# Delta-rule attention and two expert layers on one core: inputs laid out by chunk, a compact image of the inverses, and logits behind the key transposes

## The diff under test

Before the launch the inputs are laid out anew: keys and values by chunk with tokens in the partitions, queries by chunk and already transposed (dimensions in the partitions, padded to 64 with zeros), beta, gate weights and noise as their tiles hold them. Each tile is then one DMA; the query transposes on TensorE, their copies on ScalarE and the qin tiles are gone, and the gate weights, noise and beta are loaded at the start. The solver writes its blocks and their transposes into one tile F, stored by one DMA; eight DMAs read blocks from there into the diagonal blocks of tile inv, whose other parts VectorE zeroes once. On TensorE the key-query products move up to where the query transposes were, the output transposes move ahead of the coupling product, and the logits behind the key transposes of the next round, into another bank. The zeroing of the tail of expert_out is spread over the rounds. The output's batch order in the tiles changes with the layout.

```diff
-        qin = [sb(f"qin{i}", [P, H, BP, C]) for i in range(2)]
-        qT = [sb(f"qT{i}", [P, H, P]) for i in range(2)]
+        qT = [sb(f"qT{i}", [P, H, P]) for i in range(3)]
-        TT = [sb(f"TT{i}", [P, U, C]) for i in range(2)]
-        TN = [sb(f"TN{i}", [P, U, C]) for i in range(2)]
+        inv = [sb(f"inv{i}", [P, U, 2, C]) for i in range(2)]
+        TT = [t[:, :, 0, :] for t in inv]
+        TN = [t[:, :, 1, :] for t in inv]
-        fs = [sb(f"fs{i}", [P, BK, BK]) for i in range(2)]
-        fsn = [sb(f"fsn{i}", [P, BK, BK]) for i in range(2)]
+        F = [sb(f"F{i}", [P, 2, BK, 2 * BK]) for i in range(2)]
...
         @block.sync
-            def load(src, dst, c, done):
-                for bp in range(BP):
-                    for half in range(2):
-                        sp.dma_start(dst(bp, rows(half)),
-                                     src[2 * bp + half, :, c * C:(c + 1) * C, :].rearrange("h s d -> s h d")).then_inc(done, 16)
+            def load_k(x):
+                sp.dma_start(kin[x % 2][:, :, :], k[x]).then_inc(k_in[x % 2], 16)
+            def load_v(x):
+                sp.dma_start(vin[x % 2][:, :, :], v[x]).then_inc(v_in[x % 2], 16)
+            def load_q(x):
+                sp.dma_start(qT[x % 3][:, :, :], q[x]).then_inc(q_in[x % 3], 16)
...
+            def inverse_out(x):
+                sp.dma_start(img_i, F[x % 2][:, :, :, :].rearrange("p m t s -> p (m t s)")).then_inc(inv_out, 16)
+            def inverse_blocks_in(x):
+                for blk in range(NBK):
                     for half in range(2):
+                        at = C * half + BK * blk
+                        wide = 2 * BK if blk % 2 == 0 else BK
+                        sp.dma_start(inv[x % 2][at:at + BK, :, :, BK * blk:BK * blk + wide].rearrange("t u m s -> t (u m) s"),
+                                     bass.AP(img_i.tensor, (2 * blk + half) * U * 4 * BK * BK,
+                                             [[2 * BK, BK], [2 * BK * BK, 2 * U], [1, wide]])).then_inc(inv_in[x % 2], 16)
             load_k(0)
             load_k(1)
-            sp.wait_ge(made, 8)
+            sp.dma_start(bs[:, :, :], beta).then_inc(beta_in, 16)
             load_q(0)
             load_v(0)
+            load_q(1)
+            load_v(1)
+            load_q(2)
+            sp.dma_start(rt["wgn"][:, :, :], gate).then_inc(gate_in, 16)
+            sp.dma_start(rt["nz"][:, :, :], noise).then_inc(noise_in, 16)
             for c in range(FIRST, NCH):
+                x, y = c + 3, c + 2
+                if there(y):
+                    wait(sp, solved, y + 1)
...
+                    inverse_out(y)
+                    if c >= 0:
+                        sp.wait_ge(x0_mm, BP * (c + 1))
+                    sp.wait_ge(inv_out, 16 * (y + 1))
+                    inverse_blocks_in(y)
...
-                if there(c + 2):
-                    x = c + 2
-                    sp.wait_ge(solved, x + 1)
...
-                    for blk in range(NBK):
-                        sp.dma_start(diagonal(img_t, blk), fs[x % 2][solver_rows(blk), :, :]).then_inc(t_out, 16)
-                        sp.dma_start(diagonal(img_n, blk), fsn[x % 2][solver_rows(blk), :, :]).then_inc(t_out, 16)
...
-                    load_image(TT[x % 2], img_t, t_in[x % 2])
-                    load_image(TN[x % 2], img_n, t_in[x % 2])
+                    gram_blocks_in(x)
...
-                if c == 3:
-                    sp.wait_ge(zero_made, 2)
-                    sp.dma_start(ys[TAIL[0]:TAIL[1], :].rearrange("(r p) d -> p r d", p=P),
-                                 zero[:, :].unsqueeze(1).to_broadcast([P, (TAIL[1] - TAIL[0]) // P, DM])).then_inc(tail_cleared, 16)
-                if c == 0:
-                    for j in range(JD):
-                        sp.dma_start(rt["wgn"][:, j, 0:E], w_gate[j * P:(j + 1) * P, :]).then_inc(gate_in, 16)
-                        sp.dma_start(rt["wgn"][:, j, E:2 * E], w_noise[j * P:(j + 1) * P, :]).then_inc(gate_in, 16)
...
+                if c >= 0:
+                    for n in range(TAILS):
+                        at = TAIL[0] + P * (TAILS * c + n)
+                        if at < TAIL[1]:
+                            sp.wait_ge(zero_made, 1)
+                            sp.dma_start(ys[at:at + P, :], zero[:, :]).then_inc(tail_cleared, 16)
...
         @block.gpsimd
-            for blk in range(NBK):
-                for half in range(2):
-                    for bp in range(BP):
-                        at = 2 * U * blk + U * half + H * bp
-                        pool.dma_start(bs[at:at + H, :, :],
-                                       beta[2 * bp + half].rearrange("h (c b t) -> b h c t", b=NBK, t=BK)[blk]).then_inc(beta_in, 16)
...
         @block.tensor
             for c in range(FIRST, NCH):
                 if c >= 1:
                     k_state(c)
-                    turn_y(c - 1)
                 if there(c + 3):
                     turn_k(c + 3)
+                if c >= 1:
+                    logits(c - 1)
                 if c >= 0:
                     solve_first(c)
...
-                if c >= 1:
-                    logits(c - 1)
                 if c < 0 and there(c + 2):
-                    turn_q(c + 2)
                     k_q(c + 2)
                 if there(c + 1):
                     merge_gram(c + 1)
                 if c >= 0 and there(c + 2):
-                    turn_q(c + 2)
+                    k_q(c + 2)
                 if there(c + 1):
                     merge_left(c + 1)
-                if c >= 0 and there(c + 2):
-                    k_q(c + 2)
+                if 0 <= c < NCH - 1:
+                    turn_y(c)
                 if there(c + 1):
                     couple(c + 1)
...
+def laid_out(inputs):
+    q = np.zeros((NCH, BP, C, H, A, C), inputs["q"].dtype)
+    q[:, :, 0:D] = inputs["q"].reshape(A, BP, H, NCH, C, D).transpose(3, 1, 5, 2, 0, 4)
...
```

More of the change, by code:

```diff
@@ L113, in slots_of, with attention @@
     return nc.vector.tensor_copy(dst[:, lo:hi], r["slotf"][:, lo:hi])
-def attention(nc, q, k, v, beta, w_gate, w_noise, noise, img_k, img_t, img_n, xs, ys, xall, ident, rt, region_rows):
-    B, H, S, D = q.shape
-    N, E = noise.shape
+def attention(nc, dims_of, q, k, v, beta, gate, noise, img_k, img_i, xs, ys, xall, ident, rt, region_rows):
+    B, H, S, D, E = dims_of
+    N = B * S
     DM = H * D
@@ L143, in attention @@
         XB, YB, TB, GB = (0, 2, 4, 6)
-        kin = [sb(f"kin{i}", [P, BP, H, D]) for i in range(2)]
-        vin = [sb(f"vin{i}", [P, BP, H, D]) for i in range(2)]
-        qin = [sb(f"qin{i}", [P, H, BP, C]) for i in range(2)]
+        kin = [sb(f"kin{i}", [P, U, D]) for i in range(2)]
+        vin = [sb(f"vin{i}", [P, U, D]) for i in range(2)]
         kn = [sb(f"kn{i}", [P, H, BP, C]) for i in range(4)]
         kT = [sb(f"kT{i}", [P, H, P]) for i in range(3)]
-        qT = [sb(f"qT{i}", [P, H, P]) for i in range(2)]
+        qT = [sb(f"qT{i}", [P, H, P]) for i in range(3)]
         KK = [sb(f"KK{i}", [P, U, C]) for i in range(3)]
         PT = [sb(f"PT{i}", [P, U, C]) for i in range(2)]
-        TT = [sb(f"TT{i}", [P, U, C]) for i in range(2)]
-        TN = [sb(f"TN{i}", [P, U, C]) for i in range(2)]
+        inv = [sb(f"inv{i}", [P, U, 2, C]) for i in range(2)]
+        TT = [t[:, :, 0, :] for t in inv]
+        TN = [t[:, :, 1, :] for t in inv]
         G16 = sb("G16", [P, U, C // 2])
@@ L177, in attention @@
         TAIL = (2 * N, ys.shape[0])
+        TAILS = -(-(TAIL[1] - TAIL[0]) // (P * NCH))
         gx = sb("gx", [P, BP, DM])
@@ L186, in attention @@
         v_in = [sem(f"v_in{i}") for i in range(2)]
-        q_in = [sem(f"q_in{i}") for i in range(2)]
+        q_in = [sem(f"q_in{i}") for i in range(3)]
         beta_in = sem("beta_in")
@@ L190, in attention @@
         noise_in = sem("noise_in")
-        image_zeroed = sem("image_zeroed")
-        kk_out = sem("kk_out")
         diag_in = [sem(f"diag_in{i}") for i in range(2)]
-        t_out = sem("t_out")
-        t_in = [sem(f"t_in{i}") for i in range(2)]
+        inv_in = [sem(f"inv_in{i}") for i in range(2)]
         made = sem("made")
@@ L198, in attention @@
         zero_made = sem("zero_made")
+        kk_out = sem("kk_out")
+        inv_out = sem("inv_out")
+        blocks_zeroed = sem("blocks_zeroed")
         consts = sem("consts")
@@ L268, in _ @@
         def _(sp):
-            def load(src, dst, c, done):
-                for bp in range(BP):
-                    for half in range(2):
-                        sp.dma_start(dst(bp, rows(half)),
-                                     src[2 * bp + half, :, c * C:(c + 1) * C, :].rearrange("h s d -> s h d")).then_inc(done, 16)
[L275 to L290, removed]
-                for half in range(2):
-                    sp.dma_start(img[:, U * C * half:U * C * (half + 1)], src[rows(half), :, :].rearrange("p u t -> p (u t)")
-                                 ).then_inc(done, 16)
@@ L295, in load_image @@
```

(229 more changed lines are left out.)

3 lines of the change are left out of this document (removed).

## What the kernel has to compute

```python
def _attn_ref(q, k, v, beta):            # 4 batches, 8 heads, 768 tokens, 48 dims
    k_n = k / (np.linalg.norm(k, axis=-1, keepdims=True) + 1e-06)
    for t in range(S):
        kt, vt, bt = (k_n[:, :, t], v[:, :, t], beta[:, :, t, None])
        y[:, :, t] = np.einsum('bhd,bhde->bhe', q[:, :, t], state)
        v_old = np.einsum('bhde,bhd->bhe', state, kt)
        state = state + bt[:, :, :, None] * np.einsum('bhd,bhe->bhde', kt, vt - v_old)

def _moe_ref(x, w_gate, w_noise, noise, w1, w2):      # 3072 tokens, 384 wide, 8 experts, top 2
    noisy_logits = x @ w_gate + np.log1p(np.exp(x @ w_noise)) * noise
    top2 = np.argpartition(-noisy_logits, 2, axis=1)[:, :2]
    ...                                               # weights: softmax of the two
    out[mask] += top2_w[mask, k, None] * (np.maximum(x[mask] @ w1[e], 0.0) @ w2[e])

def _moe2_ref(x, w_in, w_out):
    h = x @ w_in
    return (h * np.clip(h + 3.0, 0.0, 6.0) / 6.0) @ w_out
```

## Baseline

| | |
|---|---|
| median of three runs | 1435.44 us (1431.58 to 1439.48) |
| the profiled execution's own time | 1437.74 us |
| span of the profile | 1436.0 us |
| TensorE matmuls busy | 1291.2 us, 90% |
| VectorE, ScalarE, GpSimd busy | 460.8, 373.1, 447.3 us |
| mean granted TensorE clock | 0.929 of full |

### Profiler output for the unedited kernel

One profiled execution on the slowest core, in us unless ns is written; L12 is line 12 of the kernel. 1 busy time (PEld: TensorE's weight loads), 2 busy tenths in 40 slices (PEclk: granted clock), 3 DMA queues, 4 the chain that ended last, 5 costly groups with the idle time before them and its releaser, 6 DMA issues. The chain is left out here.

```text
span 1436.0 us, 33713 instructions
## 1 busy us (share of the span) xinstructions
PE 1291.2 (90%) x14424; PEld 1225.8 (85%) x14425; DVE 460.8 (32%) x1033; ACT 373.1 (26%) x750; POOL 447.3 (31%) x574
## 2 busy tenths in 40 slices
PE   4698989999940999999999999996899999999998
PEld 4588889888840999999989999995798989898987
DVE  3131322324215222222222222223433343343432
ACT  3121222232212122222222222223223333332332
POOL 6542223433725743424242733332310101010000
PEclk9996978889665999999999999998899999999999
DMA  6666575564536233131313223131211111110000
GB/s 131 116 133 110 110 189 95 109 114 84 182 114 214 97 124 131 44 131 44 131 44 131 94 81 132 44 131 60 72 33 34 34 33 33 35 31 22 8 15 22
DMA packets 201203, 125.47 MB, mean 87 GB/s; under 512 B 161344, under 2 KB 185136, under 8 KB 200720
## 3 DMA queue, kind: packets, MB, share of 16 engines
q1 hardware_dynamic: 187968, 76.70, 22.6%
q0 software_dynamic: 13136, 47.30, 9.6%
HBM read 81.22 MB, written 42.73 MB: 86 GB/s over the span
## 5 line engine op out<-in xcount | busy, mean ns | idle before, releaser
L1192 DVE SCALAR_TENSOR_TENSOR hlo<-mbank,hhi 128x256 fp32r<-128x256 f32 x232 | 98.6, 425 | 351.5 <-ACT hhi L1145 351.5
L1145 ACT ACTIVATE hhi<-mbank 128x256 fp32r<-128x256 f32 x232 | 89.0, 383 | 365.8 <-PE mbank L1231 365.8
L1081 POOL TENSOR_TENSOR whi<-raw,unit 128x6144 fp32r<-128x6144 f32 x8 | 83.4, 10423 | 276.3 <-PE mbank L1244 263.1
L1244 PE MATMUL mbank<-whi,hhi 128*128 128x384 f32 x464 | 161.8, 349 | 0.0
L1244 PE MATMUL mbank<-wlo,hhi 128*128 128x384 f32 x464 | 157.5, 339 | 0.0
L1244 PE MATMUL mbank<-whi,hlo 128*128 128x384 f32 x464 | 156.6, 338 | 0.0
L1426 DVE SCALAR_TENSOR_TENSOR xall<-xall,mbank 128x512 f32<-128x512 f32 x96 | 66.1, 689 | 238.4 <-ACT xall L1362 238.4
L1324 POOL DMA_INDIRECT xall<-expert_out,slots x48 | 47.9, 997 | 289.4 <-DVE xall L1385 228.4
L1362 ACT ACTIVATE xall<-mbank,three 128x512 f32<-128x512 f32 x96 | 66.0, 688 | 270.2 <-PE mbank L1461 270.2
L1475 PE MATMUL mbank<-whi,ghi 128*128 128x384 f32 x384 | 131.4, 342 | 0.1
L1475 PE MATMUL mbank<-wlo,ghi 128*128 128x384 f32 x384 | 129.9, 338 | 0.0
(11 more groups left out here) (219 smaller groups left out, 2167.5 us busy)
## 6 DMA issues: line engine op xcount, KB each, us to landing
raw<-in_moe_w POOLq DMA_DIRECT2D x14, 1536.0 KB, 10.0
xin<-expert_in SPq DMA_DIRECT2D x30, 384.0 KB, 3.2
expert_out<-yb SPq DMA_DIRECT2D x29, 384.0 KB, 2.5
gram_image<-KK SPq DMA_DIRECT2D x24, 256.0 KB, 3.4
TT<-inverse_image SPq DMA_DIRECT2D x24, 256.0 KB, 3.9
TN<-inverse_image_n SPq DMA_DIRECT2D x24, 256.0 KB, 4.8
kin<-in_k SPq DMA_DIRECT2D x48, 96.0 KB, 4.1
qin<-in_q SPq DMA_DIRECT2D x48, 96.0 KB, 3.5
```

Source lines behind the costliest of these rows:

```text
L1081: nc.gpsimd.tensor_tensor(whi[par][:, :], raw[:, :], unit[:, 0:1].to_broadcast([P, WC]), ALU.mult).then_inc(hi_split, 1)
L1145: nc.scalar.activation(hhi[:, f, :], bank[b][:, 0:TE], ACT.Relu).then_inc(hhi_done[b], 1)
L1192: nc.vector.scalar_tensor_tensor(out=hlo[:, f, :], in0=bank[b][:, 0:TE], scalar=0.0, in1=hhi[:, f, :].bitcast(F32), op0=ALU.max, op1=ALU.s ...
L1244: last = nc.tensor.matmul(bank[6 + r][:, 0:DM], h[:, f, r * P:(r + 1) * P], w[par][:, WH + f * DM:WH + (f + 1) * DM], start=(f == 0 and n ...
```

## Measured

The edit cost 1.4% of the run time.

The changed kernel takes 1456.5 us (median of four runs, 1450.1 to 1464.3) against 1435.1 us: a ratio of 1.0142, with a 95% interval of 1.011 to 1.0174. It is slower by 1.4%, clear of the noise but within the 2% that count as the same time, where 1386 us were forecast. Ratios and intervals here leave out any run that lies over 1.5% above the fastest run of the same kernel, which bears on the last experiment alone.

The account below looks back on a forecast made before the run. The prediction took TensorE, busy 301 of 330 us, to bound the attention stage. Start 9, queries 14, gate weights 8 and clock 19 us summed to 50 us saved, for 1386 us, between 1358 and 1412.

Parts of the forecast that it names:

- it bounds the stage: Attention stage, 72.9 to 403 us: TensorE, busy 301 of 330 us, sets the time by its instructions and 1.2 GHz stretches.
- The way in which it was said to end slower: Small block loads between solver and merge come late, 2 us a round beyond all gains: about 1457 us; slower had 0.03.
- The start, 9 us: Latency chain before the first inverse reaches TensorE at 55.94 us: shorter inverse leg and earlier key loads save 9 us.
- 4 were forecast: Start, from the first inverse's store to its last load: one store and eight block loads save about 4 us.
- 5 were forecast: Start: key loads issued in one instruction, with the beta loads off GpSimd, save about 5 us.
- Queries 14 us: Rounds on TensorE: eight query transposes fewer save some 1.3 us in each of 11 rounds, 14 us.
- gate weights 8 us: TensorE's wait of 7.62 us for the gate weights goes, since they are loaded early: 8 us.
- clock 19 us: Rounds on TensorE, granted clock 0.83: fewer gaps ahead of which the clock falls save 19 us, about a third of the excess.
- DMA load: Attention stage, DMA busy 0.58: loads in long pieces should leave fewer gaps, counted within the 19 us for the clock.

Follow-up runs that it names:

- the last experiment: The changed kernel with the Gram part put back ahead of the inverse part, four query buffers and the query load first: 1394.5 us, ratio 0.9647.

## Review

### Why the prediction was wrong

The prediction was 1386 us, faster; the kernel took 1456.5 us, slower. The main cause is the order of SyncE's issues. The changed kernel stores and reloads the inverse of one chunk before it sends for the Gram blocks of the next, so that the solver on GpSimd waits for DMAs that stand behind a wait for the solver itself: a ring. With the Gram part alone put back ahead of the inverse part, and all else of the change kept, the kernel took 1397.3 us, 59 us less; with the new order alone put into the old kernel it took 1490.1 us, 56 us more than the old kernel.

- **The step that failed: "it bounds the stage".** The prediction took it from the profile that TensorE, busy 301 of 330 us, bounds the stage of the rounds, and summed what leaves TensorE. That fits the old kernel, and the new one with the Gram part put back (26.9 us a round, TensorE busy 264 of 296 us, SyncE waiting for the Gram matrix behind TensorE). In the changed kernel the ring bounds it, and SyncE waits 145.1 us for the solver. One turn is solver 13.2 us, store and block loads of the inverse 7.8 us, the load of values 0.6 us, Gram store and blocks 8.7 us, 30.2 us in all; eleven turns took 31.0 us each on average, and a round 32.1 us. The old round was 29.9 us. TensorE was busy 12 us less than before in the stage and idle 37 us more, and waited 35.6 us for queries and 8.0 us for inverse blocks. The diff showed the move; the prediction read its DMAs by number and size, and not by which wait stands ahead of which issue.
- **The way in which it was said to end slower.** The prediction named block loads that come late in each round, 2 us a round, 1457 us. The time came out so, and the round grew by 2.2 us, but that is luck, for the reason given, many small pieces, is not it. The same eight loads, with the Gram blocks sent for first, belong to a kernel of 1397.3 us, and the old loads, without small pieces and in the new order, to one of 1490.1 us. In the ring their 5 us are part of the turn; what they cost outside it was not measured. The chances of 0.03 for slower and 0.03 for the same time were far too low for a change that reorders the one queue that serves the solver.
- **The start, 9 us.** 7.1 us: the first product with an inverse came at 48.87 us instead of 55.94 us. From the issue of the first inverse's store to that product it took 8.6 us instead of 13.3 us, 4.8 us less where 4 were forecast; what lies ahead of that store gave 2.3 us where 5 were forecast.
- **Queries 14 us, gate weights 8 us, clock 19 us: 41 us in the rounds.** With the new order the rounds grew instead. With the Gram part put back, 11 rounds took 295.6 us against 328.7 us, 33 us less, and the time fell by 36.9 us where the prediction had 50 us. The traces divide the 33 us. The query transposes had taken 16.1 us in ten of these rounds. TensorE's other instructions, nearly the same in number, took about 19 us less, at a clock of 0.89 instead of 0.83. Its idle time was 31 us instead of 29 us: the wait for the gate weights was gone, but waits elsewhere came in its place. So the term for the queries came out, that for the clock too if the 19 us are put down to it, and the 8 us for the gate weights did not.
- **The clock.** With the new order it went the other way from the forecast: 0.83 of full before, 0.79 after, 0.89 with the Gram part put back. The low level went with the waits: behind each of the seven waits for queries, of 2.6 to 8.4 us, 58 of the 64 key-query products took 2.98 to 3.00 us; with the Gram part put back they wait for no queries and took 1.71 us in four rounds, though up to 2.95 us in others. So the ring cost waits, and slower stretches beside them; how many of its 59 us are the clock's was not measured. The Trainium skill, in "TensorE: Matmul & The Clock Gate", section "What's actually happening", says that the clock is 1.2 GHz when TensorE has been idle and 2.4 GHz when it has been busy; the trace agrees, in the longer durations behind the waits.
- **DMA load.** The change cut DMA's busy share in the rounds from 0.58 to 0.42, and with the new order the rounds grew all the same. What a DMA queue has to move says little where its issuer stands still for 145 us.

### What to carry to other kernels

When a diff moves issues within an in-order queue, write down for each issue the waits that stand ahead of it, and follow them: if one leads back to an engine that needs a later issue of the same queue, there is a ring, and its turn (here 31 us) is a floor under the period, whatever the busy shares say. Send first for what the slowest consumer needs next, and put behind it what waits for that consumer's last result. A wait seen at one DMA (here the queries) may be only where the delay lands: with the queries loaded early and the order kept, TensorE's 35.6 us of waits for queries were gone and its waits for inverse blocks grew from 8.0 to 41.9 us.

### What the runs showed that was not expected

Fewer and longer DMAs did not make the order less important. Against the old kernel's 1434.2 us, the whole change with the Gram part put back gained 36.9 us; the new order cost the old kernel 55.9 us and left the changed one 22.3 us behind. The order was worth 56 to 59 us with either set of loads, more than all other parts of the change together.
